# Attention and gated MLP on one core: batch 1's norms from a second reading in tiles 0 to 3, all weights prepared ahead of tile 0, split w_out reloaded per unit

## The diff under test

Of batch 1 only the first two groups (eight chunks) are still squared in the head. The other 39 chunks are read a second time, one per phase, from the third phase of tile 0 to the fifth of tile 3, into six slots; ScalarE squares a chunk and GpSimd (18 chunks) or VectorE (the rest) adds it. The norms of batch 1 are taken in tile 3 and its softmax in tiles 3 and 4. Weight pieces 3 to 5 are scaled, summed and split in the head. The split w_out is written to a DRAM tensor once, and the two chunks that a unit needs are read back for each unit, into two buffers by turns; the slots and sums lie in the room that this frees. Some small results of the norms and of the first root mean square lie in PSUM instead of SBUF, and the wait for the mixed x moves from the start of tile 0 to its first projection.

```diff
+    AHEAD = 2
+    RAWS = GROUPS + AHEAD
+    STREAM = CHUNKS - TC * AHEAD
+    SLOTS = 6
+    FROM_PHASE = 2
+    NORMS1 = 3
+    EARLY = 3
...
+    wo_rows = nc.dram_tensor("wo_rows", [UNITS, P, 4 * C], f32, kind="Internal").ap()
...
-        wo_hi = sb("wo_hi", [P, NF, C], f32r)
-        wo_lo = sb("wo_lo", [P, NF, C], f32r)
+        wo = sb("wo", [P, NF, 2, C], f32r)
...
+        fresh = over("fresh", [P, SLOTS, 2 * C], "wo", 4 * 2 * C)
+        sqr_sum = over("sqr_sum", [P, 2 * C], "wo", (4 + SLOTS) * 2 * C)
+        sqr_more = over("sqr_more", [P, 2 * C], "wo", (5 + SLOTS) * 2 * C)
...
+        def streamed(s, ph):
+
+            i = PHASES * s + ph - FROM_PHASE
+            return range(i, i + 1) if 0 <= i < STREAM else range(0)
+
+        def by_gpsimd(i):
+            return 1 <= (i + FROM_PHASE) % PHASES <= 5
...
-                    sp.wait_ge(sq_done, 2 * (G - RING + 1))
+                    if G - RING < RAWS:
+                        sp.wait_ge(sq_done, 2 * (G - RING + 1))
...
+            def wo_store(piece):
+                sp.wait_ge(wo_done, piece + 1)
+                fs = slice(WO_CHUNKS * piece, WO_CHUNKS * (piece + 1))
+                us = slice(WO_CHUNKS // 2 * piece, WO_CHUNKS // 2 * (piece + 1))
+                sp.dma_start(wo_rows[us, :, :].rearrange("u p e -> p u e"),
+                             fl(wo[:, fs, :, :]).rearrange("p (u f) k c -> p u (f k c)", f=2)).then_inc(wo_stored, 16)
+
+            def wo_load(G):
+                u = G % UNITS
+                if G == 2:
+                    sp.wait_ge(wo_stored, 16 * WO_PIECES)
+                sp.wait_ge(out_mm, 4 * (G - 1))
+                sp.dma_start(fl(wo[:, 2 * (G % 2):2 * (G % 2) + 2, :, :]).rearrange("p f k c -> p (f k c)"),
+                             wo_rows[u, :, :]).then_inc(wo_loaded[G % 2], 16)
+
+            def fresh_load(i):
+                r = i % SLOTS
+                if i == 0:
+                    sp.wait_ge(wo_stored, 16 * WO_PIECES)
+                if i >= SLOTS:
+                    if by_gpsimd(i - SLOTS):
+                        sp.wait_ge(fresh_added, gpsimd_adds(i - SLOTS + 1))
+                    else:
+                        sp.wait_ge(fresh_sq, i - SLOTS + 1)
+                for w, src in enumerate((qv, kv)):
+                    sp.dma_start(fresh[:, r, w * C:(w + 1) * C], src[1, :, TC * AHEAD + i, :]).then_inc(fresh_in[r], 16)
 
...
+                if G in GV_BEFORE:
+                    gv_piece(GV_BEFORE[G])
+                if G in V_BEFORE:
+                    v_tile(0, V_BEFORE[G])
+                if G in WO_BEFORE:
+                    wo_piece(WO_BEFORE[G])
                 group(G)
...
+            for piece in range(WO_PIECES):
+                wo_store(piece)
+            for i in range(SLOTS):
+                fresh_load(i)
 
+                for u in range(UNITS):
+                    G = UNITS * s + u
+                    if s > 0 and u in (0, 1):
+                        store(s - 1, u)
+                    if s + 1 < TILES and u in (2, 3):
+                        pass_x(s + 1, u - 2)
+                    if s + 2 < TILES and u in (4, 5):
+                        v_tile(s + 2, u - 4)
+                    for ph in (2 * u - 2, 2 * u - 1):
+                        for i in streamed(s, ph):
+                            if i + SLOTS < STREAM:
+                                fresh_load(i + SLOTS)
+                    if 2 <= G + 1 < UNITS * TILES:
+                        wo_load(G + 1)
...
+            def fresh_add(i):
+                if not by_gpsimd(i):
+                    return
+                k = gpsimd_adds(i)
+                pool.wait_ge(fresh_sq, i + 1)
+                if k == 0:
+                    pool.wait_ge(sqr_summed, 1)
+                else:
+                    pool.wait_ge(fresh_added, k)
+                nc.gpsimd.tensor_tensor(sqr_sum[:, :], sqr_sum[:, :], fresh[:, i % SLOTS, :], ALU.add)\
+                    .then_inc(fresh_added, 1)
...
-            for u in range(EARLY):
+            for u in range(UNITS):
+                if u == EARLY:
+                    pool.wait_ge(diag_done, 1)
                 sum_piece(u)
+                if u == EARLY + 1:
+                    pool.wait_ge(vt_done, 2)
                 piece_lo(u)
-                sum_lo(u)
+                if u > 0:
+                    sum_lo(u - 1)
+            sum_lo(UNITS - 1)
...
+                    if s == 0 and u == 1:
+                        sum_squares()
+                    for i in streamed(s, 2 * u - 1):
+                        fresh_add(i)
                     hid_low(G, 0, vs[:, 3, :])
                     if G == UNITS * TILES - 1:
                         continue
                     multiply(G, 1, vs[:, 2, :], gs[:, 2, :], c22_done)
                     multiply(G, 2, vs[:, 0, :], gs[:, 0, :], c21_done)
+                    for i in streamed(s, 2 * u):
+                        fresh_add(i)
...
-                f = 2 * u + (item in (1, 2))
+                f = 2 * (G % 2) + (item in (1, 2))
...
-                        elif item == 1:
+                        elif item == 0:
+                            pe.wait_ge(x_mixed, 3)
+                        else:
                             pe.wait_ge(s_copied, 1)
-                    if s == 0 and f % WO_CHUNKS == 0:
-                        pe.wait_ge(wo_done, f // WO_CHUNKS + 1)
+                    if item == 0:
+                        if G < 2:
+                            pe.wait_ge(wo_done, 1)
+                        else:
+                            pe.wait_ge(wo_loaded[G % 2], 16 * (G // 2))
...
+            turn_x0(1)
             raw_scores(GROUPS + 10)
-            turn_x0(1)
             raw_scores(GROUPS + 11)
-            pe.wait_ge(x_mixed, 3)
-            pe.wait_ge(acc_done, adds(2 * GROUPS - 1))
+            pe.wait_ge(acc_done, adds(RAWS - 1))
...
-                        if s == 0 and ph == 7:
-                            pe.wait_ge(x_sq, 8)
+                        if s == NORMS1 and ph == 6:
+                            pe.wait_ge(x_sq, 4 * (NORMS1 + 2))
                             norms(1, ps_x)
-                        if s == 0 and ph == 11:
-                            pe.wait_ge(norms_read, 2)
+                        if s == NORMS1 and ph == 9:
                             spread(1, ps_x)
...
+            def fresh_squares(i):
+                part = fresh[:, i % SLOTS, :]
+                k = vector_adds(i)
+                act.wait_ge(fresh_in[i % SLOTS], 32 * (i // SLOTS + 1))
+                if by_gpsimd(i):
+                    dst = part
+                elif k == 0:
+                    dst = sqr_more[:, :]
+                else:
+                    dst = ps_x
+                    if k > 1:
+                        act.wait_ge(more_added, k - 1)
+                nc.scalar.activation(dst, part, ACT.Square).then_inc(fresh_sq, 1)
...
+            piece_hi(3)
+            squares(GROUPS + 1)
+            copy_spread(0, ps_first[0][:, P:])
+            sum_hi(3)
+            piece_hi(4)
+            exponentials(0)
             nc.scalar.activation(warm[:, :], gcol[:, 0:1], ACT.Silu)
+            attention_hi(0)
+            vt_high(0, 0)
+            vt_high(0, 1)
+            piece_hi(5)
+            sum_hi(4)
+            x_squares(0, 0, ps_first[0])
+            vt_high(0, 2)
+            x_squares(0, 1, ps_first[1])
+            vt_high(0, 3)
+            sum_hi(5)
+            wo_hi_piece(0)
+            x_squares(0, 2, ps_first[0])
+            x_scale(0, 0)
+            wo_hi_piece(1)
+            x_squares(0, 3, ps_first[1])
+            wo_hi_piece(2)
+            act.wait_ge(x0_turned, 1)
+            for h in range(H):
+                last = nc.scalar.activation(xf[:, h, :], ps_first[h][:, :], ACT.Copy)
+            last.then_inc(x_turned, 1)
+            x_scale(0, 1)
             act.wait_ge(x_turned, 1)
             x_high(0, B11)
+            act.wait_ge(raw_mm, 2 * GROUPS - 3)
             x_high(0, B21)
-            act.wait_ge(raw_mm, 2 * GROUPS - 3)
...
+                    for i in streamed(s, 2 * u - 1):
+                        fresh_squares(i)
                     silu(G, gs[:, 2, :], gs[:, 2, :], c22_done)
                     silu(G, gs[:, 0, :], gs[:, 0, :], c21_done)
-                    if s == 0 and u < UNITS - EARLY:
-                        piece_hi(EARLY + u)
...
-                    if s == 0 and u < UNITS - EARLY:
-                        piece_lo(EARLY + u)
...
+            def fresh_more(i):
+                k = vector_adds(i)
+                if by_gpsimd(i) or k == 0:
+                    return
+                dve.wait_ge(fresh_sq, i + 1)
+                if k > 1:
+                    dve.wait_ge(more_added, k - 1)
+                nc.vector.tensor_tensor(sqr_more[:, :], sqr_more[:, :], ps_x, ALU.add).then_inc(more_added, 1)
...
-            add_squares(GROUPS + 7)
-            add_squares(GROUPS + 8)
+            fold_squares(1)
             x_rms(0, 1)
```

(118 more changed lines are left out.)

83 lines of the change are left out of this document (18 added, 65 removed).

## The program it belongs to

```python
# q, k, v: [2, 6016, 256]; w_gate, w_val: [256, 1536]; w_out: [1536, 256]; all float32
qn = q / (np.linalg.norm(q, axis=1, keepdims=True) + 1e-06)
kn = k / (np.linalg.norm(k, axis=1, keepdims=True) + 1e-06)
s = kn.transpose(0, 2, 1) @ qn / tau
s = s - s.max(-1, keepdims=True)
a = np.exp(s)
a /= a.sum(-1, keepdims=True) + 1e-09
x = (v @ a).reshape(12032, 256)

rms = np.sqrt(np.mean(x * x, axis=-1, keepdims=True) + 1e-06)
xn = x / rms * rms_g
g = xn @ w_gate
out = (g / (1 + np.exp(-g)) * (xn @ w_val)) @ w_out
```

## Baseline

| | before |
|---|---|
| time, median of 3 runs | 1271.66 us (1269.52 to 1271.87) |
| span of the profiled execution | 1267.4 us |
| TensorE matmul (PE) | 1233.8 us, 97% |
| TensorE weight load (PEld) | 1031.9 us, 81% |
| VectorE (DVE) | 839.0 us, 66% |
| ScalarE (ACT) | 667.2 us, 53% |
| GpSimd (POOL) | 821.8 us, 65% |
| DMA | 77.63 MB, HBM at 60 GB/s over the span |

### One profiled run, no edit

The page is one execution under the profiler, slowest core; times in us unless marked ns, Lnnn a source line. Parts: engine busy times, 40 slices in busy tenths (PEclk is TensorE's granted clock), DMA queues, the critical chain, the costliest instruction groups (busy, mean ns, idle before and its releaser), DMA issues.

```text
span 1267.4 us, 16588 instructions
## 1 busy us (share of the span) xinstructions
PE 1233.8 (97%) x5736; PEld 1031.9 (81%) x5736; DVE 839.0 (66%) x1424; ACT 667.2 (53%) x1295; POOL 821.8 (65%) x654
## 2 busy tenths in 40 slices
PE   8997799999999999999999999999999999999998
PEld 7885677888888788888888888788788788788897
DVE  4787677766766756756657757757656666666665
ACT  6595564465455454454454454455455455454443
POOL 3513767658758657767767767756856856856753
PEclk9999999999999999999999999999999999999999
DMA  9971021113112112112112112112103013011001
GB/s 356 336 275 29 1 62 39 34 34 68 34 34 67 34 34 67 34 35 67 34 34 67 34 35 67 34 32 69 26 26 84 17 34 76 14 34 38 21 14 26
DMA packets 168598, 77.63 MB, mean 61 GB/s; under 512 B 146498, under 2 KB 162370, under 8 KB 168514
## 3 DMA queue, kind: packets, MB, share of 16 engines
q1 hardware_dynamic: 168514, 76.57, 22.5%
HBM read 52.95 MB, written 23.59 MB: 60 GB/s over the span
## 4 chain that ended last, share of the span: by engine, by line
PE 81%; POOL 8%; ACT 3%; DVE 3%; issue 3%; DMA 1%; SPq 0%; POOLq 0%; ACTq 0%; DVEq 0%
PE ps_rp L517 33%; PE ps_out L517 26%; PE ps_qx L517 18%; PE ps_out L531 4%; POOL xo_lo L440 3%; POOL vs L453 2%; POOL hid_lo L446 2%; DMA raw<-in_k_dram 1%; ACT ps_qx L738 1%; DVE vs L1163 1%; ACT ps_rp L738 1%; ACT xo_hi L830 0%; DVE sqr_acc L973 0%; DVE gs L1163 0%; POOL vt_lo L421 0%
## 5 line engine op out<-in xcount | busy, mean ns | idle before, releaser
L446 POOL TENSOR_TENSOR hid_lo<-vs,hid_hi 128x512 fp32r<-128x512 f32 (+1 forms) x287 | 387.4, 1366 | 170.8 <-ACT hid_hi L847 170.7
L517 PE MATMUL ps_rp<-xo_hi,wc_hi 128*128 128x512 f32 (+1 forms) x720 | 283.4, 394 | 13.5 <-DVE vs L1163 3.6
L847 ACT ACTIVATE hid_hi<-vs 128x512 fp32r<-128x512 f32 (+1 forms) x288 | 173.3, 618 | 233.5 <-POOL vs L453 145.3
L517 PE MATMUL ps_rp<-xo_lo,wc_hi 128*128 128x512 f32 (+1 forms) x720 | 278.5, 387 | 0.0
L517 PE MATMUL ps_rp<-xo_hi,wc_lo 128*128 128x512 f32 (+1 forms) x720 | 278.1, 386 | 0.0
L1163 DVE TENSOR_TENSOR gs<-gs,ps_rp 128x512 f32<-128x512 f32 (+1 forms) x216 | 145.7, 674 | 175.2 <-PE ps_rp L517 154.1
L517 PE MATMUL ps_out<-hid_hi,wo_hi 128*128 128x512 f32 (+1 forms) x576 | 222.1, 386 | 3.7 <-POOL hid_lo L446 3.7
L517 PE MATMUL ps_out<-hid_hi,wo_lo 128*128 128x512 f32 (+1 forms) x576 | 221.6, 385 | 0.0
L517 PE MATMUL ps_out<-hid_lo,wo_hi 128*128 128x512 f32 (+1 forms) x576 | 221.6, 385 | 0.0
L840 ACT ACTIVATE gs<-gs 128x512 f32<-128x512 f32 (+1 forms) x216 | 134.1, 621 | 128.7 <-DVE gs L1163 126.2
L1163 DVE TENSOR_TENSOR vs<-vs,ps_rp 128x512 f32<-128x512 f32 (+1 forms) x216 | 146.1, 676 | 71.8 <-PE ps_rp L517 54.4
(11 more groups left out here) (132 smaller groups left out, 1821.2 us busy)
## 6 DMA issues: line engine op xcount, KB each, us to landing
io<-in_v_dram SPq DMA_DIRECT2D x88, 128.0 KB, 3.1
out_dram<-out_t SPq DMA_DIRECT2D x88, 128.0 KB, 2.5
raw<-in_q_dram SPq DMA_DIRECT2D x21, 512.0 KB, 5.7
raw<-in_k_dram SPq DMA_DIRECT2D x21, 512.0 KB, 7.0
x_rows<-io SPq DMA_DIRECT2D x20, 512.0 KB, 2.9
io<-x_rows SPq DMA_DIRECT2D x80, 128.0 KB, 2.8
w_raw<-in_moe_w_gate_dram SPq DMA_DIRECT2D x6, 256.0 KB, 5.6
w_raw<-in_moe_w_val_dram SPq DMA_DIRECT2D x6, 256.0 KB, 6.6
```

The source lines that it names most:

```text
L446: nc.gpsimd.tensor_tensor(hid_lo[:, item, 0:w], src[:, 0:w], fl(hid_hi[:, item, 0:w]), ALU.subtract)\
L517: last = nc.tensor.matmul(ps, lhs[a], rhs[c], start=start and i == 0, stop=stop and i == 2, skip_group_check=goes_on)
L847: nc.scalar.activation(hid_hi[:, item, 0:w], src[:, 0:w], ACT.Copy).then_inc(hid_hi_done, 1)
```

## Expected

TensorE was taken to set the time, so only its waits at the step into tile 0 and inside tile 0 could gain. The terms 3 + 7 + 2 - 2.5, about 10 us, gave 1261.5 us, range 1253 to 1271.

## On the chip

Run time went down by 1.1%.

The changed kernel takes 1257.39 us (1254.43 to 1257.85, 4 runs) where the kernel before takes 1271.33 us: a ratio of 0.9886, with a 95% interval of 0.9869 to 0.9903. That is 13.9 us less; 1261.5 us were forecast. The profiled execution has a span of 1254.6 us (1267.4 before) and a time of 1257.85 us.

A forecast was written before the change was run, and what follows sets the result against it.

The forecast's parts named there:

- Tile 0 gives back 7 of 11.4 us and 2 us of clock: Inside tile 0, from 110 to 160 us: 7 of TensorE's 11.4 us idle regained, plus 2 us of clock.
- The head ends about 3 us earlier, since the raw scores stay: Stage ahead of tile 0: mixing overlaps the last raw scores, whose 86.9 us stay, so it ends about 3 us earlier.
- The stream of 39 chunks hides, for 1.5 us: Tiles 0 to 3: squaring and adding 39 chunks mostly fits free time of ScalarE, VectorE and GpSimd; 1.5 us charged.
- The strongest way to the other side: Each of 39 insertions delays a sum TensorE awaits by about 0.4 us, 15 us in all, giving 1276 us; slower: 0.14.
- The inverse norms in one block cost 1 us: Inverse norms of batch 1, now run in one block: 1 us charged against the gain.
- The reload of w_out costs nothing: Reading w_out back for each unit: it has about a unit of time to land, so no cost.

## Afterwards

### Why the prediction was right

The forecast, about 10 us less at 1261.5 us with a range of 1253 to 1271, held: 1257.39 us were measured. The mechanism of the gain was right; that the total came so close is in part luck. Tile 0 gave 10.3 us more than the 9 that I had for it (7 of idle time, 2 of clock), and the late norms of batch 1 took 9.7 us more than the 1 that I charged, so the two largest errors nearly cancel.

The main cause of the measured gain is that weight pieces 3 to 5 (the last three of the six scaled, summed and split pieces of the weights) left tile 0, which fell from 113.6 to 94.3 us. With those pieces alone put back the kernel took 1276.96 us, 19.6 us more than the changed one (18.4 by the ratios to the kernel before, which was measured anew beside it), and tile 0 was 115.1 us long. That the pieces can stand in the head is due to the squares of batch 1 having left it: the pieces in the head alone, with the squares still there, shortened tile 0 to 100.2 us but delayed its start from 106.1 to 120.5 us, and the kernel took 1270.15 us against 1272.43 us before. (That is shown for one order of the head's work.) So either half by itself gains almost nothing or loses (0.9987 and 1.0031 of the time before), and both together give 0.9886.

- *Tile 0 gives back 7 of 11.4 us and 2 us of clock.* This is the term most off, with that of the norms: 19.3 us. I summed the idle time of 50 of the tile's 113.6 us, kept 4.4 us for its first unit, and took the busy time as fixed but for the clock. The first unit kept less: it fell from 15.4 to 12.2 us. Over the whole tile the idle time fell by 11.4 us and the busy time by 7.9 us. Counting products over the whole tile would have told: the tile's 435 records would take 94.1 us at the pace of the settled stretch (416 in 90 us), 19.5 us less than they took. Not all of it is the pieces': with them alone in the head tile 0 fell by 13.4 us, and 2.3 us more came in its last unit, which fell from 17.3 to 15.0 us in every kernel whose norms of batch 1 had left tile 0, with the pieces in the tile or out of it.
- *The head ends about 3 us earlier, since the raw scores stay.* They did stay (86.9 and 85.3 us), and tile 0 started 3.5 to 5.6 us earlier in the four profiled kernels with the new head, pieces included. The wait of 2.4 us behind the mixing of x is gone. With only TensorE's order undone the kernel took 1260.05 us: the order and the dropped wait are worth 2.7 us between the medians, and in the trace 2.2 us (0.7 of the head, 1.5 in the first unit of tile 0). Another 2.2 us of the head's last stretch come with the squares gone. The rest differs from run to run.
- *The stream of 39 chunks hides, for 1.5 us.* About right: tiles 1 and 2, which hold 24 of the 39, are 1.3 us longer together. The strongest way to the other side, 0.4 us for each chunk, would have made that 9.6 us.
- *The inverse norms in one block cost 1 us.* Wrong by 9.7 us: tiles 3 and 4 are 10.7 us longer. I priced the block by its own few operations and left out the norm products (16 records of one column), the softmax of batch 1, which moved there too, and the clock, which was granted at 0.66 behind the norm products and at 0.60 behind the wait for the block. Cutting the block did not help, since the cut operations moved beside GpSimd's: cut coarsely the kernel took 1257.79 us, cut finely 1258.19 us. With 8 norm products in place of 16 it took 1254.99 us, which the noise does not set apart from the 1257.39 us; in the trace the eight products less are worth 0.6 us.
- *The reload of w_out costs nothing.* No sign of a cost: tiles 5 to the end, with about 512 KB read back in every unit, took 660.3 us against 660.2 us. It was not taken away by itself.

By units, counted from 0 in each tile, the 10.7 us divide so in the traces: unit 3 of tile 3, with the norm products, grew from 15.1 to 18.9 us, unit 4, with the block of roots, from 15.0 to 19.4, and the first two units of tile 4, where the softmax stands, by 3.4 us together; all other units of the two tiles took 0.8 us less. Without a fall of the clock the same unit 3 took 17.25 us (in three other kernels) and the same unit 4 17.8 us (in one). So the norm products cost 2.1 us, the roots 2.8, the two falls of the clock 3.2 and the softmax 3.4. The softmax's share goes by its place and by the wait of 1.9 us behind it. In the kernel before VectorE began the same softmax in tile 1, which took 96.6 us without a wait of TensorE; that points to the place and not the work itself, but no run moved it. What stays open is why the clock falls in some executions and not in others.

### What to carry to other kernels

Moving work out of a stage that is tight pays only if the stage that takes it in has room; test the two halves apart, since here each by itself gave at most 0.13% and the pair 1.1%. Size a stalled stage of a TensorE-bound kernel by its products per time against a settled stage, over the whole of the stage (here that gives 19.5 us where 19.3 were gained), and not by idle time (13.6 us in all), which leaves out the slower clock and the restarts. Rare work that is put into a settled loop is not priced by its own duration: place each of its operations by what the other engines do at that moment.

### What the runs showed of the hardware

Some of VectorE's small operations on operands in SBUF stretch while GpSimd runs. Two scaled products of the scores by a row, 128x256 each, took 1.00 us in the head of the changed kernel, where one operand lies in PSUM, beside a running GpSimd operation; in tile 3, with both operands in SBUF and GpSimd at work, they took 3.03 us:

```profile
60.09 2.49 POOL L464 TENSOR_TENSOR wc_lo<-w_sum,wc_hi 128x512 fp32r<-128x512 f32 x2
...
61.36 1.00 DVE L1172 SCALAR_TENSOR_TENSOR s_norm<-ps_out,kfac,rq_b 128x256 f32<-128x256 f32 x2 [3.86 <-ACT rq_b L888]
...
492.30 3.03 DVE L1172 SCALAR_TENSOR_TENSOR s_norm<-s_norm,kfac,rq_b 128x256 f32<-128x256 f32 x2
492.33 1.29 POOL L514 TENSOR_TENSOR hid_lo<-vs,hid_hi 128x512 fp32r<-128x512 f32 x1
493.57 1.47 POOL L521 TENSOR_TENSOR vs<-vs,gs 128x512 f32<-128x512 f32 x1
```

The Trainium skill, page "SBUF — State Buffer", section "Who interferes with whom", says that a VectorE instruction with two SBUF inputs contends with a GpSimd instruction that reads SBUF, and that the loser waits for the whole instruction; the traces agree, in the numbers just given. An operation on 128x2 went from 0.22 us in the changed kernel, GpSimd idle, to 1.24 us beside GpSimd where the roots were cut finely, about the length of one GpSimd operation of 1.3 to 1.4 us.

TensorE's clock fell without any idle time of TensorE before it. In the changed kernel 16 one-column products and two smaller ones ran from 448.4 us without a gap; from 451.4 us products of 512 columns, 0.23 us apart before, stood 0.43 us apart for some 3 us, which is the lower of the two levels (1.2 and 2.4 GHz), and the granted clock was 0.66 from 452 to 456 us:

```profile
447.94 0.39 PE L613 MATMUL ps_qx<-xo_lo,wc_hi 128*128 128x512 f32 x1
448.17 0.39 PE L613 MATMUL ps_qx<-xo_hi,wc_lo 128*128 128x512 f32 x1
...
451.78 0.63 PE L613 MATMUL ps_rp<-xo_lo,wc_hi 128*128 128x512 f32 x1
452.21 0.63 PE L613 MATMUL ps_rp<-xo_hi,wc_lo 128*128 128x512 f32 x1
```

Of the four other kernels with the same products, one showed the same fall and three none. Behind the wait of 2.1 us for the block of inverse roots the clock fell in three of the four kernels that have it. In either place the fall made the unit of the tile that it came in 1.6 us longer (18.9 against 17.25 us, 19.4 against 17.8).
